# A convolution's last contraction: 4 x (91 + 91) rows become 4 x 127 + 2 x 110

**Profiler page.** How to read it: one execution, slowest core, us unless ns; L and a number is a source line. 1 busy time by engine, 2 the same in 40 slices (tenths; PEclk the granted TensorE clock), 3 DMA queues, 4 the chain that set the end, 5 groups by cost and what they waited for, 6 DMA issues and landing times.

```text
span 1661.0 us, 27022 instructions
## 1 busy us (share of the span) xinstructions
PE 1640.1 (99%) x9550; PEld 1578.4 (95%) x9550; DVE 1340.3 (81%) x2109; ACT 1190.7 (72%) x2265; POOL 481.8 (29%) x261
## 2 busy tenths in 40 slices
PE   8999999999899999999999999999999999999999
PEld 7899888778799999999999999999999999999998
DVE  5756998999778888788887888878888788887886
ACT  3344666677577777777777777777777777777776
POOL 0000000000034444334443344433444334443333
PEclk9999999999999999999999999999999999999999
DMA  8979689996511111111112111121111211112100
GB/s 226 293 241 297 188 243 302 281 255 184 165 36 55 45 45 45 58 51 45 45 45 63 52 45 45 45 63 46 45 45 45 66 49 45 45 45 64 45 20 15
DMA packets 158926, 167.66 MB, mean 101 GB/s; under 512 B 10440, under 2 KB 136936, under 8 KB 158792
## 3 DMA queue, kind: packets, MB, share of 16 engines
q1 hardware_dynamic: 158272, 165.75, 33.7%
q10 hardware_dynamic: 520, 0.18, 0.1%
HBM read 115.10 MB, written 50.79 MB: 100 GB/s over the span
## 4 chain that ended last, share of the span: by engine, by line
PE 94%; DMA 2%; DVE 2%; ACT 1%; issue 1%; SPq 0%; ACTq 0%; DVEq 0%
PE f_ps L647 11%; PE o_ps L664 11%; PE o_ps L662 11%; PE f_ps L649 11%; PE f_ps L648 11%; PE o_ps L663 11%; PE a_ps L542 7%; PE b_ps L614 4%; PE y_ps L638 3%; PE x_ps L571 3%; PE y_ps L637 3%; PE x_ps L572 3%; PE x_ps L573 3%; DMA bd<-Bs 1%; PE a_ps L526 1%
## 5 line engine op out<-in xcount | busy, mean ns | idle before, releaser
L922 DVE SCALAR_TENSOR_TENSOR gf<-ng,oma,f_ps 128x390 f32<-128x390 f32 x1024 | 611.7, 619 | 161.5 <-ACT ng L771 153.8
L506 POOL TENSOR_TENSOR gl<-gf,gh 128x780 fp32r<-128x780 f32 x255 | 481.2, 1887 | 867.4 <-ACT gh L775 867.4
L771 ACT ACTIVATE ng<-f_ps 128x390 f32<-128x390 f32 x1024 | 501.3, 490 | 205.3 <-PE f_ps L649 190.7
L775 ACT ACTIVATE gh<-gf 128x780 fp32r<-128x780 f32 x512 | 438.7, 857 | 72.4 <-DVE gf L922 67.9
L647 PE MATMUL f_ps<-zh,wa 128*128 128x390 f32 x1024 | 354.4, 346 | 1.9 <-DVE zl L912 1.9
L662 PE MATMUL o_ps<-gh,wa 128*128 128x390 f32 x1024 | 349.2, 341 | 2.7 <-DVE gl L927 1.5
L664 PE MATMUL o_ps<-gh,wa 128*128 128x390 f32 x1024 | 347.9, 340 | 0.0
L649 PE MATMUL f_ps<-zh,wa 128*128 128x390 f32 x1024 | 347.9, 340 | 0.0
L663 PE MATMUL o_ps<-gl,wa 128*128 128x390 f32 x1024 | 346.6, 338 | 0.0
L648 PE MATMUL f_ps<-zl,wa 128*128 128x390 f32 x1024 | 346.2, 338 | 0.0
L927 DVE TENSOR_TENSOR gl<-gf,gh 128x780 fp32r<-128x780 f32 x257 | 249.9, 972 | 67.5 <-ACT gh L775 59.5
(11 more groups left out here) (75 smaller groups left out, 1832.9 us busy)
## 6 DMA issues: line engine op xcount, KB each, us to landing
xvb<-in_xv SPq DMA_DIRECT2D x64, 392.0 KB
fm<-dft SPq DMA_DIRECT2D x91, 256.0 KB, 3.4
bd<-Bs SPq DMA_DIRECT2D x90, 256.0 KB, 3.5
pq<-bd SPq DMA_DIRECT2D x122, 182.0 KB
spill<-sp_sb SPq DMA_DIRECT2D x72, 192.0 KB, 4.0
A<-spill SPq DMA_DIRECT2D x36, 384.0 KB, 5.3
xgb<-in_xg SPq DMA_DIRECT2D x64, 195.0 KB, 2.9
out<-ob SPq DMA_DIRECT2D x64, 195.0 KB, 2.0
```

The lines of the kernel that those rows point to most:

```text
L506: pool.tensor_tensor(gl[:, p % GP, :, 0:W], gf[p % FP][:, :, 0:W], gh[:, p % GP, :, 0:W].bitcast(F32), ALU.subtract).then_inc(gl_pool, 1)
L771: act.activation(ng[:, q % NR, 0:W], f_ps[:, q % FR, 0:W], ACT.Relu, scale=-1.0).then_inc(ng_ready, 1)
L775: act.activation(gh[:, p % GP, :, 0:W], gf[p % FP][:, :, 0:W], ACT.Copy).then_inc(gh_ready, 1)
L922: dve.scalar_tensor_tensor(gf[p % FP][:, q % 2, 0:W], ng[:, q % NR, 0:W], oma[:, j:j + 1], f_ps[:, q % FR, 0:W], ALU.mult, ALU.add).then_i ...
```

**Starting point.**

| what | before |
|---|---|
| median of 3 runs | 1660.81 us |
| profiled execution | 1662.8 us |
| span of its trace | 1661.0 us |
| TensorE busy | 1640.1 us, 99% of the span |
| VectorE busy | 1340.3 us, 81% |
| ScalarE busy | 1190.7 us, 72% |
| granted TensorE clock | 9 or more tenths in all 40 slices |
| DMA share in the last stage | 1 to 2 tenths; 6 to 9 tenths in the first two stages |
| last stage, `conv` | 8 matmuls a tile, 64 tiles, from 443.2 us on |
| store of the last `k` to `bd`, issue to landing | 2.3 us |

**Reference program.**

```python
u = x * v                                   # x, v: (2, 12480, 128)
h = (relu(pos_emb @ w1) @ w2) * exp(-0.01 * pos)[:, None]
y = irfft(rfft(u, n=2*S, axis=1) * rfft(h, n=2*S, axis=0)[None], n=2*S, axis=1)[:, :S]
x = (x * y).reshape(B * S, D)               # 24960 tokens, 128 features
f = x @ w_in                                # 128 -> 2048
g = maximum(f, 0) + alpha * minimum(f, 0)
out = g @ w_out                             # 2048 -> 128
```

**Change tried.** The real contraction keeps its 91 rows and takes 36 of the imaginary ones along (127 rows, `MAIN`). The other 55 imaginary rows of two neighbouring units stand one above the other (110 rows, `REST`), and a block diagonal table contracts them in one matmul over both units' columns (196 or 194). A tile so takes 4 matmuls of 98 or 97 columns and 2 of 196 or 194. The loads of a tile are cut to match, eight DMAs for two; VectorE makes four smaller operations of two. `inverse(k)` becomes two matmuls of 256 columns with tables of opposite sign. The last `k` reaches `pq` by way of `bd`. The first two gate inputs and tables are loaded 8 steps of `k` sooner, and rows 0 to 63 of the first two tiles within the last 8 steps. Left out below: the declarations of `im`, `d3`, and of the tiles in their new shapes but one line.

```diff
@@ -67,6 +67,10 @@
 OFF = [sum(WIDTHS[0:n]) for n in range(GN + 1)]
 T = 512
 RINGS = 4
+KM = 36
+KR = K1 - KM
+MAIN = K1 + KM
+REST = 2 * KR
 D3S = 3
 LAG = 6
 FR = 5
@@ -145,10 +149,10 @@
                 wa.append(sb(c, f"wa{p}", [128, 8, 128], F32R if p < 8 else F32))
                 gap = AE - 8 * 128
                 for name, shape, dt in {
-                    0: [("pq0", [K1, 2, 2, 2, D], F32), ("pq1", [K1, 2, 2, 2, D], F32)],
+                    0: [("pq0", [MAIN, 2, 2, D], F32), ("pr0", [REST, 2, D], F32), ("pq1", [MAIN, 2, 2, D], F32), ("pr1", [REST, 2, D], F32)],
                     4: [("gf0", [128, 2, T], F32), ("gf1", [128, 2, T], F32)],
                     5: [("gf2", [128, 2, T], F32), ("zh", [128, 2, T], F32R)],
                     6: [("zf", [128, 2, T], F32), ("zl", [128, 2, T], F32R)],
...
@@ -305,11 +309,18 @@
 
             return Y[:, (k + 1) % 2, :, :] if k == K1 - 1 else Bs[:, k % 2, :, :]
 
-        def load_late(eng, k, t):
-
-            for n in range(2):
-                row = 64 * t + 1 + n
-                eng.dma_start(pq[0][k:k + 1, t, :, n, :], evacuated(k)[row:row + 1, :, 0:D]).then_inc(pq_loaded[0], 16)
+        def load_pairs(eng, c, t, k0, k1):
+
+            q, b, row = c % RINGS, c % 2, c // 2 * 2 + 1 + 64 * t
+            eng.dma_start(pq[q][k0:k1, t, :, :], bd[k0:k1, t, b, row:row + 2, :]).then_inc(pq_loaded[q], 16)
+            if k0 < KM:
+                eng.dma_start(pq[q][K1 + k0:K1 + min(k1, KM), t, :, :], bd[k0:min(k1, KM), 1 - t, b, row:row + 2, :])\
+                   .then_inc(pq_loaded[q], 16)
+            if k1 > KM:
+                first = max(k0, KM)
+                for n in range(2):
+                    eng.dma_start(pr[q][n * KR + first - KM:n * KR + k1 - KM, t, :], bd[first:k1, 1 - t, b, row + n, :])\
+                       .then_inc(pq_loaded[q], 16)
 
         def first_tile(i, late, j):
 
@@ -431,56 +442,60 @@
                     load_weights(past - LOT)
                 if k % 2 and LOT + WL <= past < 2 * LOT + WL:
                     reload(past - WL)
-                if k in (K1 - 9, K1 - 7):
-                    load_gate((k - K1 + 9) // 2)
-                if k in (K1 - 8, K1 - 6):
-                    load_table((k - K1 + 8) // 2)
-
-            def load_first(k0, k1):
-
-                for t in range(2):
-                    row = 64 * t + 1
-                    sp.dma_start(pq[0][k0:k1, t, :, 0:2, :], bd[k0:k1, :, 0, row:row + 2, :]).then_inc(pq_loaded[0], 16)
+                if k in (K1 - 17, K1 - 15):
+                    load_gate((k - K1 + 17) // 2)
+                if k in (K1 - 16, K1 - 14):
+                    load_table((k - K1 + 16) // 2)
+                if k in (K1 - 8, K1 - 6, K1 - 4, K1 - 2):
+                    for p in range(2):
+                        sp.wait_ge(b_stored[p], 64 // 2 * 16)
+                    load_pairs(sp, (k - K1 + 8) // 4, (k - K1 + 8) // 2 % 2, 0, 64)
 
             store_b(K1 - 3)
             store_b(K1 - 2)
             for p in range(2):
                 sp.wait_ge(b_stored[p], (K1 - 3) // 2 * 16)
-            load_first(0, K1 - 3)
-            sp.wait_ge(b_evac, K1)
-            load_late(sp, K1 - 1, 0)
-            for p in range(2):
-                sp.wait_ge(b_stored[p], (K1 - 1) // 2 * 16)
-            load_first(K1 - 3, K1 - 1)
+            for t in range(2):
+                load_pairs(sp, 0, t, 64, K1 - 3)
             store_b(K1 - 1)
-
             for p in range(2):
                 sp.wait_ge(b_stored[p], KTOT[p] * 16)
-
-            def load_rows(c, t, slot, n, row):
-
-                sp.dma_start(pq[c % RINGS][:, t, :, slot:slot + n, :], bd[:, :, c % 2, row:row + n, :])\
-                  .then_inc(pq_loaded[c % RINGS], 16)
+            load_pairs(sp, 0, 0, K1 - 3, K1)
+
+            def load_row(c, t, row):
+
+                q, b = c % RINGS, c % 2
+                sp.dma_start(pq[q][0:K1, t, 1, :], bd[:, 0, b, row, :]).then_inc(pq_loaded[q], 16)
+                sp.dma_start(pq[q][K1:MAIN, t, 1, :], bd[0:KM, 1, b, row, :]).then_inc(pq_loaded[q], 16)
+                sp.dma_start(br[q][KR:REST, t, :], bd[KM:K1, 1, b, row, :]).then_inc(pq_loaded[q], 16)
+
+            def load_slot(c, t, row):
+
+                q, b = c % RINGS, c % 2
+                sp.dma_start(pq[q][0:K1, t, 0, :], bd[:, t, b, row, :]).then_inc(pq_loaded[q], 16)
+                sp.dma_start(pq[q][K1:MAIN, t, 0, :], bd[0:KM, 1 - t, b, row, :]).then_inc(pq_loaded[q], 16)
+                sp.dma_start(pr[q][0:KR, t, :], bd[KM:K1, 1 - t, b, row, :]).then_inc(pq_loaded[q], 16)
 
             def load_part(c):
                 g = c // 2
                 if c >= RINGS:
                     sp.wait_ge(bb_ready, c - RINGS + 1)
                 if g < NG - 1:
-                    load_rows(c, 0, 0, 2, g * 2 + 1)
-                    load_rows(c, 1, 0, 2, g * 2 + 65)
+                    for t in range(2):
+                        load_pairs(sp, c, t, 0, K1)
                 else:
-                    load_rows(c, 0, 0, 1, 63)
-                    load_rows(c, 1, 0, 1, 127)
-                    load_rows(c, 0, 1, 1, 0)
-                    load_rows(c, 1, 1, 1, 64)
+                    sp.wait_ge(conv_ready, c - RINGS + 1)
+                    for t in range(2):
+                        load_slot(c, t, 63 + 64 * t)
+                        load_row(c, t, 64 * t)
 
             def store_tile(i):
                 sp.wait_ge(o_evac, i + 1)
                 sp.dma_start(out[:, i * W:(i + 1) * W], ob[:, i % 2, 0:W]).then_inc(o_stored[i % 2], 16)
 
-            for c in range(1, RINGS - 1):
-                load_part(c)
+            for t in range(2):
+                load_pairs(sp, 1, t, 64, K1)
+            load_part(2)
             for i in range(NT):
                 if 1 <= i < NT - 1:
                     load_gate(i + 1)
@@ -611,7 +626,8 @@
                 pe.wait_ge(y_ready, k + 1)
                 if k >= 2:
                     pe.wait_ge(b_evac, k - 1)
-                pe.matmul(b_ps[:, p, :, :], im[:, :], Y[:, p, :, :], start=True, stop=True).then_inc(b_ready, 1)
+                pe.matmul(b_ps[:, p, 0, :], im[:, 0, :], Y[:, p, 0, :], start=True, stop=True)
+                pe.matmul(b_ps[:, p, 1, :], im[:, 1, :], Y[:, p, 1, :], start=True, stop=True).then_inc(b_ready, 1)
 
             for s in range(K1 + 2):
                 if s < K1:
@@ -627,15 +643,15 @@
                 q, g = i % RINGS, i // 2
                 pe.wait_ge(bb_ready, i + 1)
                 pe.wait_ge(d3_loaded[g % D3S], (g // D3S + 1) * 16)
-                for n in range(GN):
-                    sign, pair = n // 2, n % 2
-                    if g == NG - 1 and pair:
-                        re, im_ = pq[q][:, sign, 0, 1, :], pq[q][:, sign, 1, 1, :]
-                    else:
-                        re, im_ = bb[q][:, 1 - sign, 0, pair, :], bb[q][:, sign, 1, pair, :]
-                    y, w = y_ps[:, OFF[n]:OFF[n + 1]], WIDTHS[n]
-                    pe.matmul(y, re, d3[:, g % D3S, n, 0, 0:w], start=True, stop=False)
-                    mm = pe.matmul(y, im_, d3[:, g % D3S, n, 1, 0:w], start=False, stop=True)
+                for sign in range(2):
+                    w = OFF[2 * sign + 2] - OFF[2 * sign]
+                    pe.matmul(y_ps[:, OFF[2 * sign]:OFF[2 * sign + 2]], br[q][:, sign, :],
+                              d3[0:REST, g % D3S, 1, 2 * sign * ROWS:2 * sign * ROWS + w], start=True, stop=False)
+                    for pair in range(2):
+                        n = 2 * sign + pair
+                        main = pq[q][:, sign, 1, :] if g == NG - 1 and pair else bb[q][:, sign, pair, :]
+                        mm = pe.matmul(y_ps[:, OFF[n]:OFF[n + 1]], main, d3[0:MAIN, g % D3S, 0, n * ROWS:n * ROWS + WIDTHS[n]],
+                                       start=False, stop=(pair == 1))
                 mm.then_inc(conv_ready, 1)
 
             def hidden(q):
@@ -729,9 +745,6 @@
                 if 2 <= k < K1 - 1:
                     act.wait_ge(b_stored[k % 2], (k // 2) * 16)
                 act.activation(evacuated(k), b_ps[:, k % 2, :, :], ACT.Copy).then_inc(b_evac, 1)
-                if k == K1 - 1:
-                    act.wait_ge(b_evac, k + 1)
-                    load_late(act, k, 1)
 
             def evacuate_filter(k):
                 p = k % 2
@@ -763,6 +776,10 @@
                 if 0 <= s < K1:
                     evacuate_filter(s)
 
+
+            for p in range(2):
+                act.wait_ge(b_stored[p], KTOT[p] * 16)
+            load_pairs(act, 0, 1, K1 - 3, K1)
 
             def negative(q):
                 act.wait_ge(f_ready, q + 1)
@@ -889,17 +906,21 @@
                     weights(*weight_piece(s))
 
 
-            def pair_sum(c):
+            def combined(c, sign, op):
                 q = c % RINGS
-                dve.wait_ge(pq_loaded[q], 32 * (c // RINGS + 1) + (32 if c // 2 == NG - 1 else 0) + (96 if q == 0 else 0))
+                rest = KR if c // 2 == NG - 1 else REST
```

(52 more changed lines are left out.)

**Forecast.** TensorE was taken to bound the last stage, so `conv`'s saving comes off the end: 1660.8 - 12.8 (`conv`) + 1 (split inverse) + 4 (passage) + 0.5 (clock) = 1653.5 us, between 1648 and 1659.

**Effect.** The kernel now needs 0.58% less time.

The kernel after takes 1652.10 us in the median of 5 runs (1650.53 to 1654.21), the kernel before 1660.81 in 5 runs of its own; the ratio is 0.9942, with a 95% interval from 0.9929 to 0.9955, so 7 to 12 us less. The profiled execution took 1653.17 us, its span is 1651.4 us, 9.6 less than the span of before.

What follows compares the result with a forecast made beforehand.

Steps and rivals of the forecast that it cites:

- The main cause: Last stage, `conv`: a tile's matmuls take 1.58 us in place of 1.78, 0.20 less, times 64 makes 12.8 us off.
- The floor under narrow matmuls: Last stage, `conv`: 98 columns take 0.22 us, 0.165 by columns; 196 stand above the floor at 0.33 to 0.36.
- VectorE and the DMAs: Last stage: VectorE's smaller operations, 162 of 200 us busy, and eight DMAs a tile, share 0.17, stay hidden behind TensorE.
- The split inverse: Second stage: two more instructions a step cost up to 2.4 us over 91 steps; VectorE bounds part, so 1 us counted.
- The passage between the stages: Between second and last stage: six DMAs of about 0.68 us, the last store and three loads start VectorE about 4 us later.
- The clock: Between the stages: TensorE idles some 6 us instead of 2.3, so its clock may fall for a moment, costing 0.5 us.

**Why the prediction was right, and which of its terms were off.**

The change was forecast to make the kernel faster, 1653.5 us between 1648 and 1659; measured were 1652.1 us, against 1660.8 before.

**The main cause.** In the last stage TensorE has no gap, and the contraction of a tile took eight float32 matmuls of 98 columns at 0.22 us each. The change makes it four such and two of 196 columns at 0.33 to 0.36: 1.53 us in place of 1.75. Over the last stage this gave 13.5 us (1183.9 to 1170.4 us from the first gate to the last), 0.214 a tile; forecast were 0.20 a tile and 12.8. That it is the count and width of the matmuls, and nothing else in the change, was shown by taking the wide ones apart again: the stretch was back at 1184.4 us and the kernel at 1665.4, 3.1 above the kernel before beside it.

**The floor under narrow matmuls.** The forecast was that 98 columns cost more than their share (0.22 against 0.165 us by the rate of 512 columns in 0.86) and that 196 stand above that floor, at 0.33 to 0.36. Both held. With 91, 110 and 127 rows a narrow matmul took the same 0.22 us, so filling the rows cost nothing. The Trainium skill, "TensorE: Matmul & The Clock Gate", section "LDWEIGHTS (loading the stationary operand)", says that a weight load goes by its columns and not by the contraction rows, P / 1.2 ns for P columns. The traces agree on the rows: weight loads with 91, 127 and 110 rows have medians of 192, 192 and 191 ns. For 128 columns the figure of the Trainium skill gives an estimate of 107 ns; the load's record in the trace lasts 192, but one load and one narrow instruction follow the next every 0.11 us (0.22 / 2), so the records overlap. That the load is the floor fits this distance, but no run here changed its columns.

**VectorE and the DMAs.** They were forecast to stay hidden in the last stage: VectorE was busy 163 of 200 us after, 162 before, at a DMA share of 0.18 and 0.17. Right.

**The split inverse.** For making the one inverse matmul of a step two, 1 us more was forecast; the pace of undisturbed steps, 2.940 to 2.947 us, makes 0.6 us in 91 steps. With the split alone in the old kernel 0 to 3.5 us more were measured, so the sign is as forecast and the size is open.

**The passage between the stages: two terms were mis-sized.** The last `k` of the second stage now reaches the last stage by way of HBM: six loads are issued, then its store, and when that has landed its rows are loaded. For the later start of VectorE 4 us had been forecast; the trace has 2.46. Each issue had been priced at 0.68 us, but the six ahead of the store took 2.49 us in all, 0.4 each, and the three between its landing and VectorE 0.87 in place of 2.0. Against that the six began at 437.4 in place of 435.7, because SyncE was held until then by the two stores before them; the forecast had no term for this. The detour by HBM put alone into the old kernel delayed VectorE by 2.35 us, so it is enough by itself; but the issues ahead of the store count as well, since with eight larger loads there in place of six VectorE began another 1.57 us later, 0.81 of it by their issue and the rest by their later beginning. Why the loads of the new kernel begin later stays open.

The clock was forecast at 0.5 us; it cost 1.5 to 1.6. TensorE stood idle for 4.63 us (forecast some 6, against 2.29 before), and its granted clock was 0.50 in the first tile's contraction. With 26 more filler matmuls, which only keep TensorE busy until VectorE has made the operands, it stayed at 1.00 and the first gate came 1.71 us sooner. The Trainium skill, "TensorE: Matmul & The Clock Gate", section "Why this matters for your kernels", advises against idle gaps between bursts of matmuls, since they bring the lower clock; here 4.63 us of idle time did so in the kernel after, and 4.64 in the old kernel with the detour. Together the passage cost 3.6 us, since that contraction and the operations ahead of it had also become 0.4 shorter, where 4.5 had been counted; that this is so near is luck, as the delay was set 1.5 too high and the clock 1.0 too low.

**The sum.** Traces: -13.5 + 3.6 + 0.3 = -9.6 us; medians: -8.7. The forecast's -7.3 lies 1.4 off. The errors of its terms do not cancel: the gain was set 0.7 too low and the passage 0.9 too high, and both make it too cautious; with the 1 us for the split, where the traces have 0.3 for all that lies outside, that is the distance to -9.6. The trace of before is one with the clock at 1.00 throughout; the 29 executions of before that ran beside the experiments show means from 0.994 to 0.999, so part of the clock's loss is in the times of before as well. How much of the passage's 3.6 us this takes back in the medians wasn't measured.

**What to carry to other kernels.**

Where TensorE is the limit, compare the time per column of a narrow matmul with that of a wide one in the same trace. If the narrow ones sit on a floor, put their rows one above the other and let a block diagonal operand serve several outputs at once: here one zero-filled matmul of 196 columns took 0.33 to 0.36 us where two of 98 took 0.44. Price the hand-over at a stage's border apart: a last piece that goes through HBM costs its landing and the issues ahead of its store, and TensorE's idle time there can cost a second time through its clock, unless fillers cover it.

**What the runs showed of the hardware that was not expected.**

- The clock can fall after TensorE has resumed work. In the old kernel with the split inverse it idled 2.17 us, ran at 1.00 again from 439.72, and the clock fell about a microsecond later, in the middle of a row of matmuls (0.70 from 440 to 442, 0.50 from 442 to 444); in the traced execution of before, after 2.29 us of idle time, it didn't fall.
- In the old kernel with the detour a 256 KB store to HBM was issued at 435.58, right behind two loads of 176 KB that had been issued in 1.8 us, and had landed only when the next load was issued at 439.42, 3.8 us later. The same store took 2.3 in the kernel after (439.90 to 442.22), behind six loads of 96 KB in all, and 2.3 behind eight loads of 352 KB in all that had been issued over 3.3 us. The store's sooner issue was so lost again. That the loads in flight are the reason fits the three cases; no run changed them alone.
- At the lower clock a narrow float32 matmul took 0.43 us, nearly twice the 0.22 at full clock: the floor grew as the clock fell.
